# An earlier bias scaling on GpSimd and separate PSUM banks for the last output tile but one

## What was changed

GpSimd scales the bias of the third pair (pair 2, into the tiles of pair 0) before it waits for the later three pieces of the first expert's weights; the wait stands now ahead of the loop, behind the split of the second of eight pieces. That piece lies in the first of the four loads, for which GpSimd has waited earlier (`w1_first`), so its split stands ahead of the wait too. In the last layer the output of tile `TT - 2` is built in the first half of `h2_ps[0]`, whose hidden rows have been read by then, and not in `out_ps`. Tile `TT - 2` now waits for the copy of tile `TT - 4` and tile `TT - 1` for the copy of tile `TT - 3`, which is the last that used `out_ps`.

```diff
+        def out_at(s):
+
+            return h2_ps[0][:, 0:DM] if isinstance(s, int) and s == TT - 2 else out_ps[:, :]
+
...
                 split_w1(0, 0)
                 copy_windows(1, 1)
-                pool.wait_ge(w1_loaded, FIRST)
                 scale_bias(2, 0)
                 split_w1(0, 1)
+                pool.wait_ge(w1_loaded, FIRST)
                 with pool.Fori(1, R // 2 - 1) as a:
...
-            def down(s, m, half):
+            def down(s, m, half, free=None):
                 if half == 0:
                     pe.wait_ge(ln_split, ONE + s + 1)
 
-                    pe.wait_ge(out_copied, s + 1)
+                    pe.wait_ge(out_copied, s + 1 if free is None else ONE + free)
...
-                        mm = nc.tensor.matmul(out_ps[:, :], x[:, m, c, :], w[:, c, :],
+                        mm = nc.tensor.matmul(out_at(s), x[:, m, c, :], w[:, c, :],
...
-            down(TT - 2, 0, 0)
+            down(TT - 2, 0, 0, free=TT - 3)
             turn_ln(TT - 1, 1)
             down(TT - 2, 0, 1)
             for half in range(2):
-                down(TT - 1, 1, half)
+                down(TT - 1, 1, half, free=TT - 2)
...
-                nc.scalar.activation(o_sb[:, m, :], out_ps[:, :], ACT.Copy).then_inc(out_copied, 1)
+                nc.scalar.activation(o_sb[:, m, :], out_at(s), ACT.Copy).then_inc(out_copied, 1)
```

## What the kernel has to compute

```python
# attention: B=2, H=8, S=768, D=64
scores = scale * (q @ k.T) - slope[h] * dist          # masked to 8 global and 96 local keys
x = softmax(scores) @ v                               # -> 1536 tokens x 512
# experts: E=4, F=1024
out = sum(p[:, e:e+1] * (relu(x @ w1[e]) @ w2[e]) for e in range(4))
# last layer
h = out @ w_in
solu = h * softmax(h)
ln = (solu - mean(solu)) / sqrt(var(solu) + 1e-6) * g_ln
return ln @ w_out                                     # 1536 x 512, fp32
```

## Where the time went without the edit

| what | value |
|---|---|
| time, median of 3 (lowest to highest) | 796.55 us (796.26 to 796.83) |
| profiled execution, its own time | 802.97 us |
| span of the profile | 801.0 us |
| TensorE matmul busy | 794.0 us, 99% |
| VectorE, ScalarE, GpSimd busy | 262.9, 164.1, 168.4 us |
| mean granted TensorE clock | 0.991 |
| granted clock from 14 to 29.9 us | 1.00 |
| VectorE's last normalised tile | begun 785.46 us, took 0.81 us |

### Its profile

How to read it: one execution, slowest core, us unless ns; L and a number is a source line. 1 busy time by engine, 2 the same in 40 slices (tenths; PEclk the granted TensorE clock), 3 DMA queues, 4 the chain that set the end, 5 groups by cost and what they waited for, 6 DMA issues and landing times.

```text
span 801.0 us, 11238 instructions
## 1 busy us (share of the span) xinstructions
PE 794.0 (99%) x3838; PEld 647.7 (81%) x3838; DVE 262.9 (33%) x586; ACT 164.1 (20%) x301; POOL 168.4 (21%) x221
## 2 busy tenths in 40 slices
PE   9999999999999999999999999999999999999997
PEld 8888888888888888888888888888888888888885
DVE  5556731121212121121212121121214268575652
ACT  4566630110101011010101101010112113222221
POOL 3333460000363000056200017620001320000000
PEclk9889999999999999999999999999999999999999
DMA  9555630000005000000500000140000000000001
GB/s 257 162 143 157 203 110 24 1 0 0 0 0 202 7 0 0 0 0 0 209 0 0 0 0 0 27 182 0 0 0 1 0 1 14 26 13 26 27 14 39
DMA packets 34133, 36.98 MB, mean 46 GB/s; under 512 B 14145, under 2 KB 25409, under 8 KB 34113
## 3 DMA queue, kind: packets, MB, share of 16 engines
q1 hardware_dynamic: 32000, 34.64, 13.5%
q10 hardware_dynamic: 2112, 2.10, 0.8%
HBM read 33.59 MB, written 3.15 MB: 46 GB/s over the span
## 4 chain that ended last, share of the span: by engine, by line
PE 93%; issue 4%; DMA 1%; SPq 0%; DVE 0%; ACT 0%; POOL 0%; DVEq 0%; POOLq 0%
PE y_ps L686 34%; PE h_ps L565 33%; PE out_ps L761 8%; PE h_ps L739 6%; PE o_ps L609 4%; PE s_ps L582 3%; PE pT_ps L592 3%; PE lnT_ps L751 1%; DMA w_raw<-in_w 1%; PE xt_ps L619 1%; DMA qk<-in_qkW 1%; PE xr_ps L697 0%; ACT o_sb L933 0%; SPq L352 0%; PE o_ps L626 0%
## 5 line engine op out<-in xcount | busy, mean ns | idle before, releaser
L1010 DVE SCALAR_TENSOR_TENSOR h_lo<-h_ps,h_hi 128x512 fp32r<-128x512 f32 x96 | 66.3, 691 | 403.7 <-ACT h_hi L821 403.7
L821 ACT ACTIVATE h_hi<-h_ps 128x512 fp32r<-128x512 f32 x96 | 57.5, 599 | 467.9 <-PE h_ps L565 467.9
L686 PE MATMUL y_ps<-w_hi,h_hi 128*128 128x512 f32 x384 | 153.2, 399 | 0.0
L686 PE MATMUL y_ps<-w_hi,h_lo 128*128 128x512 f32 x384 | 152.0, 396 | 0.0
L565 PE MATMUL h_ps<-xT_lo,w_hi 128*128 (+1 forms) x384 | 151.9, 396 | 0.0
L565 PE MATMUL h_ps<-xT_hi,w_hi 128*128 (+1 forms) x384 | 151.9, 396 | 0.0
L686 PE MATMUL y_ps<-w_lo,h_hi 128*128 128x512 f32 x384 | 151.7, 395 | 0.0
L565 PE MATMUL h_ps<-xT_hi,w_lo 128*128 (+1 forms) x384 | 151.5, 395 | 0.0
L686 PEld LDWEIGHTS y_ps<-w_hi,h_lo 128*128 128x128 f32 x384 | 72.5, 189 | 18.5
L565 PEld LDWEIGHTS h_ps<-xT_hi,w_hi 128*128 128x128 f32 x384 | 72.1, 188 | 17.8
L686 PEld LDWEIGHTS y_ps<-w_lo,h_hi 128*128 128x128 f32 x384 | 72.1, 188 | 17.4
(11 more groups left out here) (91 smaller groups left out, 777.1 us busy)
## 6 DMA issues: line engine op xcount, KB each, us to landing
w_raw<-in_w SPq DMA_DIRECT2D x7, 2048.0 KB, 9.5
qk<-in_qkW SPq DMA_DIRECT2D x24, 256.0 KB, 3.6
qk<-in_qkW SPq DMA_DIRECT2D x24, 128.0 KB, 3.9
v_sb<-in_v SPq DMA_DIRECT2D x16, 192.0 KB, 3.1
out<-o_sb SPq DMA_DIRECT2D x12, 256.0 KB, 2.0
w_raw<-in_w ACTq DMA_DIRECT2D x4, 512.0 KB, 6.7
w_raw<-in_w_in SPq DMA_DIRECT2D x1, 2048.0 KB, 8.0
w_raw<-in_w_out SPq DMA_DIRECT2D x1, 2048.0 KB, 9.6
```

The lines of the kernel that those rows point to most:

```text
L686: mm = nc.tensor.matmul(y_ps[t][:, :], h[:, c % H_RING, tok], w[:, c, :], start=(c == 0 and h is h_hi and w is w2_hi), stop=(c == FC - 1 a ...
L821: nc.scalar.activation(h_hi[:, c % H_RING, :], h_ps[c % H_RING][:, :], ACT.Relu).then_inc(hhi_ready, 1)
L1010: nc.vector.scalar_tensor_tensor(h_lo[:, c % H_RING, :], h_ps[c % H_RING][:, :], 0.0, f32(h_hi[:, c % H_RING, :]), ALU.max, ALU.subtract). ...
```

## A guess before measuring

TensorE was taken to bound the kernel nearly everywhere, so only its waits and clock count. 796.55 - 8.0 (head) - 1.7 (tail) = 786.85 us; the prediction given was 787.5 us, range 786.0 to 795.0 us.

## On the chip

Run time went down by 0.55%.

| | before | changed |
|---|---|---|
| median | 796.68 us | 793.5 us |
| lowest to highest of 13 | 795.87 to 802.41 us | 792.98 to 793.89 us |
| profiled execution | 802.97 us | 793.0 us |
| mean granted clock in the profile | 0.991 | 1.000 |

The changed kernel is faster: the medians differ by 3.2 us (0.4%). The ratio of the executions' times is 0.9945, with a 95% interval from 0.9927 to 0.9964; it is further from 1 than the ratio of the medians, since four of the 13 executions of the kernel before took 798.6 to 802.4 us and none of the changed kernel took over 793.9 us.

What follows compares the result with a forecast made beforehand.

Steps and rivals of the forecast that it cites:

- the branch without a stall: Timed runs may have no head stall and no slow stretch: only tail and perhaps 0.8 us saved, near 794.5 us; three in ten.
- the sum of the forecast: Whole kernel: 796.55 us less 8.0 us at the head and 1.7 us at the tail, 786.85 us.
- the head's term of 8.0 us: Third pair's late bias: two pairs take 30.50 us instead of 22.50, a loss of 8.0 us including 0.78 us idle.
- The mechanism behind that term: Head: late bias idles TensorE's scores 0.78 us, clock soon 0.50; with the bias moved, stall goes and clock should hold.
- The doubt that was voiced: Weights may land sooner without the profiler (802.97 us profiled, 796.55 timed), so no head loss when timed; three in ten.
- The tail's term: Last two output tiles: both 0.78 us waits for ScalarE go, restarts about 0.9 us each, 0.2 taken back: 1.7 us saved.
- The way to be slower: Third pair's window copies or GpSimd's earlier bias and split work cause new idle and another 8.0 us slow stretch: 802.85 us.

## Review

### Why the prediction was wrong in its size

The direction was right and the size was not: 787.5 us were forecast, 9.05 us less than 796.55, and 793.5 us were measured, with the medians 3.2 us apart (ratio 0.9945, 0.9927 to 0.9964). The time lies inside the stated range of 786.0 to 795.0 us, near its upper end; it does so thanks to the branch without a stall, and the sum of the forecast, 786.85 us, missed by 6.65 us.

**The main cause of the outcome.** In an ordinary execution of the kernel before, there was no slow-clock stretch to remove. Its typical time is 796.1 us with the clock at full speed; moving the bias scaling ahead of the weight wait alone gives 795.27 us, 0.9 us less, and giving the last tile but one its own PSUM banks takes it to 793.5 us, another 1.8 us less, 2.7 us together. The gain of the typical execution thus comes two thirds from the tail. The groups of executions differ by some 0.4 us: beside the changed kernel, the nine of 13 executions of the kernel before that took under 797 us had a median of 796.55 us, 3.05 us more than 793.5. The other four (798.6 to 802.4 us) raise its median to 796.68 us.

**The step that failed: the head's term of 8.0 us.** It was read from the profiled execution as if each execution had it. That execution took 802.97 us, the timed ones 796.26 to 796.83. In it the weights had landed late, TensorE idled 0.78 us at the third pair's scores, and the clock then fell to 0.50 (1.2 GHz) for 13.7 us. Two other profiles of the same kernel, of executions of 795.97 and 795.9 us, have an idle of 0.23 us and none, a clock of 1.00, and a third pair of 12.24 and 11.90 us, against 11.26 us in the changed kernel. So the term was 0.6 to 1.0 us in the typical execution, and the kernel with only the bias moved measured 0.9 us. The sum took a cost of the profiled execution off the median of executions that didn't have it.

**The mechanism behind that term was right.** The late bias does let the clock fall at times. Of 35 executions of the kernel before, 14 had a mean granted clock of 0.998 or less and took 798.2 to 803.0 us; of 12 with the bias moved alone there was none, of 13 of the changed kernel none. With the wait for weights kept and only the tail changed, 4 of 12 fell, up to 801.32 us. With the bias held back by TensorE's own progress, no weights involved, the clock fell in 1 of 11 executions at an idle of 0.65 us, in 7 of 11 at 1.04 us and in all 10 at 2.38 us. Against an execution in which the clock falls (median 801.5 us of those 14) the change is worth some 8 us, against the others 2.7.

**The doubt that was voiced had the right branch, with the wrong cause and a low chance.** The prediction gave three chances in ten that the timed executions have no stall and no slow stretch, and 794.5 us for it. That branch came, 1.0 us better, partly because 796.55 - 1.7 - 0.8 makes 794.05 and not 794.5. It put it down to the profiler. That is not what the runs show: the changed kernel took 793.0 us under the profiler and 793.5 us in the median, and the kernel before 795.97 and 795.9 us in two profiled executions. The landing of the weights varies from one profiled execution to the next: the bias began between 27.76 and 29.28 us in five profiles. The 6.4 us between the profiled execution and the median were the sign that the profile showed an unusual execution, and they were nearly the whole of the term of 8.0 us; the likeliest case should have been built without it.

**The tail's term held.** 1.7 us forecast from two waits of 0.78 us, a restart at each, and 0.2 us given back; measured 795.27 - 793.5 = 1.8 us. Most of the part given back is there as well: the last transposes take 1.02 us in the chain, the ones before them 0.87 us, so 0.15 us for the 0.2 forecast. The Trainium skill ("Perfetto Trace Analysis", "Matmuls") advises that independent groups of matmuls rotate through PSUM banks, so that emptying one overlaps the next; the two waits that went agree with it.

**The way to be slower didn't occur.** Nothing new waits: the window copies behind the weights and the split in front of them left TensorE busy in all of 26 to 50 us in the profile of the change. The bias was expected to be ready near 19 us; its scaling began at 16.84 us and was done at 18.0 us.

**What stays open** is what share of the falls in the kernel before is owed to a late landing and what share to chance at the same idle: a kernel with a fixed idle of 1.04 us showed both a held clock (795.34 us) and a fallen one (799.7 us), so the length of the idle alone doesn't decide. In the first the clock had risen to full speed 1.5 us later in the kernel than in the second, and in all five profiles with a fall it fell 27.3 us after it had risen; that the idle's place relative to this decides fits these profiles, but nothing tested it. Nor is it shown that the idle does it and not another effect of the late bias: with TensorE given more work ahead of the late bias the clock still fell once in 8 executions, at an idle of 0.56 us. The share of falls moves, too: in a third group of executions the clock fell in 12 of 20 of the kernel before, its median was 799.11 us, and the changed kernel beside it took 793.55 us, 5.6 us less. So the gain in the median is about 3 us where the clock seldom falls and twice that where it mostly does.

### What to carry to other kernels

Compare the profiled execution's own time with the median before a row is priced: where it lies well above, as here by 0.8%, a loss that only it shows belongs into a branch with a chance of its own, not into the sum. A bias, a mask or any small input on an engine's in-order queue should stand ahead of waits that it doesn't need; here that cost nothing that the runs show, and it also removed executions up to 7 us longer. Where two accumulation groups in a row share a PSUM bank and another tile's banks have been read, the second group can use those; here that saved the wait for a copy twice, about 0.9 us each.

### What the runs showed of the hardware that was not expected

- TensorE's clock fell from 2.4 to 1.2 GHz after an idle of 0.56 to 1.03 us inside an otherwise busy stretch (four profiles), and stayed low for 10.2 to 13.7 us although TensorE was busy throughout. With 1.04 us in another execution of one of these kernels it held.
- The fall came 0.4 to 1.9 us after the idle had ended, and in all five profiles that show one 27.3 us after the clock had risen to full speed.
- In the kernel whose profile shows an idle of 2.38 us it fell in all 10 executions, yet in that profile the low stretch was short: the granted clock was 0.88 from 30 to 34 us, 0.70 from 34 to 38 us and 1.00 after, and the execution took 797.86 us.
- An idle of 1.06 us (1.72 us in another profile) before 8.7 us, in the second step of the attention, was followed by a clock of 1.00, and the clock fell in none of 11 executions.
- The same four weight transfers, behind the same work, released GpSimd over a range of 1.5 us from one execution to the next (bias begun at 27.76 to 29.28 us).
